# First head's loads over two DMA queues, later loads held, four zero matmuls behind the first sums

## The edit

The first head's loads go over the queues of two engines (SyncE and ScalarE), `both_raw` first; the loads of the second head wait until those of the first head have landed. The rounding and scaling of the second head move on ScalarE from ahead of the first exponentials to behind the first and the third of them. The first head's `q_low` moves from VectorE to GpSimd, and its `k_low` moves on VectorE from ahead of the mask rows to behind them. TensorE runs 12 zero matmuls at the start in place of 16, and 4 more behind the first sums of bits; its wait for the identity moves from the start to the first transposes.

```diff
--- before.py
+++ after.py
@@ -54,7 +54,7 @@
     PAIRS = HEADS // 2
     SLOTS = 2 * TILES
     UNITS = HEADS * TILES
-    WARMING = 16
+    WARMING, KEEPING = 12, 4
     BATCH = 2
     DC = PAIRS // BATCH
     UP_CHUNKS, _, UP_COLS = w_up.shape
@@ -293,12 +293,13 @@
                 sp.wait_ge(attended, h - 3)
                 load_values(h - 2, n)
 
+        sp.dma_start(both_raw[0][0:D, :], q_t[0][0:D, :]).then_inc(both_loaded[0], 16)
         load_queries(0, 0)
-        load_keys(0, 0)
         sp.dma_start(proj_sides[0:D, :], proj[0:D, 0, 0:BIT_ROWS]).then_inc(proj_loaded, 16)
-        sp.dma_start(proj_sides[D:P, :], proj[D:P, 1, 0:BIT_ROWS]).then_inc(proj_loaded, 16)
         sp.dma_start(proj_pairs[:, :], proj[0:D, 2, 0:BIT_ROWS]).then_inc(proj_loaded, 16)
-        load_both(0, 0)
+        sp.wait_ge(both_loaded[0], 32)
+        sp.wait_ge(q_loaded[0], 16)
+        sp.wait_ge(k_loaded[0], 16)
         load_both(1, 1)
         load_queries(1, 1)
         load_keys(1, 1)
@@ -408,6 +409,7 @@
                     cut_keys(h + 1, 1 - n, SLOTS * pair + (s - LAG_NORM + 1) if begun or n else None)
 
         pool.wait_ge(pool_consts, 1)
+        cut_queries(0, 0)
         pool.wait_ge(q_low, 1)
         pool.wait_ge(k_low, 1)
         slots(0, 0, False)
@@ -524,6 +526,10 @@
                 if bringing:
                     bring_first(pair, s, 2 * begun, transpose_bank(0))
                 exponentials(pair, s, bringing)
+                if not begun and s == 0:
+                    scale_keys(0, 1)
+                if not begun and s == 2:
+                    round_queries(0, 1)
                 if i == GROUP and not last:
                     scale_keys(pair + 1, n)
                 if i == TILES - 1 and not last:
@@ -533,6 +539,9 @@
                 if begun >= 2 and s == 2:
                     round_x(pair)
 
+        act.dma_start(both_raw[0][D:P, :], k_t[0][D:P, :]).then_inc(both_loaded[0], 16)
+        act.dma_start(proj_sides[D:P, :], proj[D:P, 1, 0:BIT_ROWS]).then_inc(proj_loaded, 16)
+        act.dma_start(k_raw[0][:, :], k_t[0]).then_inc(k_loaded[0], 16)
         act.wait_ge(warm_ready, 1)
         nc.scalar.activation(warm[:, 1:2], warm[:, 0:1], ACT.Exp)
         act.wait_ge(mask_zeros[0], 3)
@@ -541,8 +550,6 @@
         nc.scalar.activation(k_main[0][:, :], k_raw[0][:, :], ACT.Copy, scale=SCALE).then_inc(k_high, 1)
         act.wait_ge(q_high, 1)
         high_of(q_mask[0][D:P, :], q_main[0][D:P, :].bitcast(F32)).then_inc(high_moved[0], 16)
-        scale_keys(0, 1)
-        round_queries(0, 1)
         slots(0, 0, False)
         slots(1, 1, False)
         with act.Fori(2, PAIRS - 1) as pair:
@@ -639,10 +646,6 @@
         nc.vector.memset(first_floor[0:BITS, :], -1.0).then_inc(dve_consts, 1)
         dve.wait_ge(dve_consts, 2)
 
-        dve.wait_ge(q_high, 1)
-        nc.vector.tensor_tensor(q_main[0][0:D, :], q_raw[0][0:D, :], q_main[0][0:D, :].bitcast(F32),
-                                ALU.subtract).then_inc(q_low, 1)
-
         def take_bits(h, n):
 
             dve.wait_ge(bits_summed, h + 1)
@@ -722,15 +725,15 @@
                 if begun >= 2 and s == TILES - 1:
                     split_low(pair)
 
-        dve.wait_ge(k_high, 1)
         dve.wait_ge(mask_zeros[0], 3)
-        nc.vector.scalar_tensor_tensor(k_mask[0][D:P, :], k_raw[0][D:P, :], SCALE, k_main[0][D:P, :].bitcast(F32),
-                                       ALU.mult, ALU.subtract).then_inc(k_low, 1)
         take_bits(0, 0)
         dve.wait_ge(first_bits_summed, 1)
         nc.vector.tensor_scalar(q_mask[0][0:BIT_ROWS, :].rearrange("p (j k) -> p j k", j=2),
                                 bank[0:BIT_ROWS, 2:4, 0:HALF], first_floor[:, :], first_scale[:, :],
                                 ALU.is_gt, ALU.mult).then_inc(bits_moved[0], 16)
+        dve.wait_ge(k_high, 1)
+        nc.vector.scalar_tensor_tensor(k_mask[0][D:P, :], k_raw[0][D:P, :], SCALE, k_main[0][D:P, :].bitcast(F32),
+                                       ALU.mult, ALU.subtract).then_inc(k_low, 1)
         dve.wait_ge(mask_zeros[1], 3)
         slots(0, 0, False)
         slots(1, 1, False)
@@ -837,6 +840,8 @@
                 pe.wait_ge(normalised, SLOTS * pair + (u + 1))
             if not first:
                 pe.wait_ge((copied_first, copied_second)[j], SLOTS * pair + u)
+            if first:
+                pe.wait_ge(pool_consts, 1)
             for c in range(GROUP):
                 k = GROUP * j + c
                 done = nc.tensor.transpose(transpose_bank(j)[:, c * P:(c + 1) * P],
@@ -909,13 +914,14 @@
         pe.wait_ge(warm_ready, 2)
         for c in range(WARMING):
             mm(score_bank(0, 0), warm_tile[:, 0:P], warm_tile[:, 0:HALF], start=True, stop=True)
-        pe.wait_ge(pool_consts, 1)
         pe.wait_ge(proj_loaded, 48)
         sum_bits(0, 0, 0, False)
         for j in two:
             done = mm(bank[0:BIT_ROWS, 2 + j, 0:HALF], proj_pairs[:, :],
                       both_raw[0][0:D, j * HALF:(j + 1) * HALF], start=True, stop=True)
         done.then_inc(first_bits_summed, 1)
+        for c in range(KEEPING):
+            mm(score_bank(0, 0), warm_tile[:, 0:P], warm_tile[:, 0:HALF], start=True, stop=True)
         slots(0, 0, False)
         slots(1, 1, False)
         with pe.Fori(2, PAIRS - 1) as pair:
```

## The computation

```python
q, k, v: (2, 8, 768, 64); proj: (64, 6)
q_bits = (q @ proj > 0); k_bits = (k @ proj > 0)          # 6 bits a row: its bucket
mask = (bucket of q)[:, None] == (bucket of k)[None, :]
scores = where(mask, q @ k.T / sqrt(64), -1e9)
attn = exp(scores - max); attn = attn / (attn.sum() + 1e-9)
x = attn @ v                                              # heads side by side: (1536, 512)
h = maximum(maximum(x @ w1, x @ w2), x @ w3)              # 512 -> 768
x = h @ w_out                                             # 768 -> 512
g = clamped quadratic gate of (x @ w_in)                  # 512 -> 2048
out = g @ w_out2                                          # 2048 -> 512
```

## Baseline

| what | before |
|---|---|
| time, median of 3 runs | 715.86 us (714.96 to 716.75) |
| the profiled execution's own time / its span | 715.69 / 713.9 us |
| TensorE busy over the span | 697.2 us (98%) |
| VectorE / ScalarE / GpSimd busy | 406.0 / 315.8 / 393.8 us |
| granted TensorE clock, mean | 0.993 |
| granted clock, 6 to 8 us / 8 to 10 us | 1.00 / 0.63 |
| granted clock, 10 to 12 us / 14 to 16 us / 16 to 18 us | 0.50 / 0.66 / 1.00 |
| TensorE busy from 0 to 40 us (sum of the stretches) | 29.82 us |
| DMA moved in the first 16 us | 3.81 MB, mean 238 GB/s, at most 407 GB/s |

### Profiler output for the unedited kernel

The page is one execution under the profiler, slowest core; times in us unless marked ns, Lnnn a source line. Parts: engine busy times, 40 slices in busy tenths (PEclk is TensorE's granted clock), DMA queues, the critical chain, the costliest instruction groups (busy, mean ns, idle before and its releaser), DMA issues.

```text
span 713.9 us, 12506 instructions
## 1 busy us (share of the span) xinstructions
PE 697.2 (98%) x3988; PEld 602.4 (84%) x3988; DVE 406.0 (57%) x734; ACT 315.8 (44%) x614; POOL 393.8 (55%) x451
## 2 busy tenths in 40 slices
PE   7799999999999999999999999999999999999997
PEld 5576666666666699999999999989999999999996
DVE  4878998989988544522444444424452244444443
ACT  4777787887786411111333334321111133333432
POOL 3776877777675824424755455362442475554541
PEclk8999999999999999999999999999999999999999
DMA  7335334433512221102121222333110212112202
GB/s 232 88 95 152 100 93 129 139 93 100 144 49 102 63 83 44 44 22 82 62 72 59 60 82 63 104 95 125 44 44 22 81 53 79 59 59 73 74 15 88
DMA packets 25115, 58.30 MB, mean 82 GB/s; under 512 B 3476, under 2 KB 5524, under 8 KB 25096
## 3 DMA queue, kind: packets, MB, share of 16 engines
q1 hardware_dynamic: 23368, 54.92, 25.3%
q10 hardware_dynamic: 1728, 3.15, 1.2%
HBM read 51.40 MB, written 3.15 MB: 76 GB/s over the span
## 4 chain that ended last, share of the span: by engine, by line
PE 87%; DVE 7%; issue 3%; DMA 1%; SPq 0%; DVEq 0%; POOL 0%; ACT 0%
PE bank L933 22%; PE bank L935 22%; PE bank L934 22%; PE bank L872 7%; PE bank L842 5%; PE bank L889 4%; PE bank L892 3%; DVE pt L662 2%; DVE k_mask L652 2%; DVE minus_max L704 2%; PE bank L829 1%; DVE x_low L697 1%; DMA q_mask<-k_mask 1%; PE bank L858 1%; DMA both_raw<-k_t 0%
## 5 line engine op out<-in xcount | busy, mean ns | idle before, releaser
L355 POOL TENSOR_TENSOR gate_cell<-identity 1x1 f32<-1x1 f32 x145 | 29.7, 205 | 291.1 <-PE bank L935 233.2
L430 POOL TENSOR_TENSOR ring_low<-ring_raw,ring_high 128x512 fp32r<-128x512 f32 (+2 forms) x52 | 106.0, 2038 | 4.3
L498 ACT ACTIVATE weights<-bank,minus_max 128x768 f32<-128x768 f32 x96 | 86.6, 902 | 41.0 <-DVE minus_max L704 36.1
L704 DVE TENSOR_REDUCE minus_max<-bank 128x1 f32<-128x768 f32 x96 | 91.6, 954 | 20.0 <-PE bank L892 19.1
L395 POOL TENSOR_SCALAR weights<-weights,row_inv,row_uniform 128x768 f32<-128x768 f32 x96 | 97.2, 1019 | 0.0
L933 PE MATMUL bank<-x_high,ring_high 128*128 x288 | 96.4, 335 | 0.0
L935 PE MATMUL bank<-x_high,ring_low 128*128 x288 | 96.4, 335 | 0.0
L934 PE MATMUL bank<-x_low,ring_high 128*128 x288 | 96.3, 335 | 0.0
L935 PE MATMUL bank<-y_high,ring_low 128*128 128x384 f32 x256 | 86.2, 337 | 0.0
L933 PE MATMUL bank<-y_high,ring_high 128*128 128x384 f32 x256 | 86.2, 337 | 0.0
L934 PE MATMUL bank<-y_low,ring_high 128*128 128x384 f32 x256 | 86.0, 336 | 0.0
(11 more groups left out here) (96 smaller groups left out, 1340.1 us busy)
## 6 DMA issues: line engine op xcount, KB each, us to landing
ring_raw<-w_up SPq DMA_DIRECT2D x12, 768.0 KB, 4.5
ring_raw<-w_in SPq DMA_DIRECT2D x32, 256.0 KB, 2.7
out_raw<-w_out SPq DMA_DIRECT2D x32, 256.0 KB, 2.7
q_raw<-q_t SPq DMA_DIRECT2D x16, 384.0 KB, 4.6
k_raw<-k_t SPq DMA_DIRECT2D x16, 384.0 KB, 5.5
both_raw<-q_t SPq DMA_DIRECT2D x16, 192.0 KB, 3.2
both_raw<-k_t SPq DMA_DIRECT2D x16, 192.0 KB, 3.4
v_raw<-v_r SPq DMA_DIRECT2D x16, 192.0 KB, 2.4
```

What stands on the lines that cost most here:

```text
L430: nc.gpsimd.tensor_tensor(ring_low[n][:, 0:cols], ring_raw[n][:, 0:cols], ring_high[n][:, 0:cols].bitcast(F32), ALU.subtract).then_inc(rin ...
L498: nc.scalar.activation(weights[:, i, :].rearrange("p (j k) -> p j k", j=2), bank[:, 2 * (i % 2):2 * (i % 2) + 2, 0:HALF], ACT.Exp, bias=mi ...
L704: nc.vector.tensor_reduce(minus_max[:, s:s + 1], bank[:, 2 * (i % 2):2 * (i % 2) + 2, 0:HALF], AX.XY, ALU.max, negate=True).then_inc(max_r ...
```

## Measured

The kernel needs nearly the same time, 0.28% more.

The change makes the kernel slower: a median of 717.97 us (716.46 to 719.07, 20 runs) against 715.76 us (714.70 to 717.59, 20 runs), a ratio of 1.0028 with a 95% interval of 1.0022 to 1.0035. The forecast was 713.5 us. The 20 runs of the change lie in two groups of ten, 716.46 to 717.75 us and 718.19 to 719.07 us, and the profiled execution is one of the slower ten.

A forecast was written before the change was run, and what follows sets the result against it. The prediction took the serial chain before the first score as the bound: 5.9 + 1.74 + 1.08 + 1.00 is about 9.8 us, first score near 10.0. That is 2.3 us earlier, all taken off the end: 713.5 us, range 712.2 to 715.2.

The forecast's parts named there:

- Only the start can change: Whole kernel: from about 40 us on, the chain that ended last is TensorE back to back, so only earlier time can change.
- What the first score saves comes off the end, 2.3 us: Start to end of kernel: the first score starts 2.3 us earlier, and the total time falls by 2.3 us.
- The last small load lands near 5.3 us and the sums end near 5.9: First loads: with both_raw first on two queues, the last small load lands near 5.3 us; sums end near 5.9, not 8.36.
- The query sums at full clock take 1.3 us: Query sums before the first score: about 1.3 us in place of 2.52, from 0.30 us a full-speed zero matmul.
- VectorE then sets the pace, 1.74 + 1.08 + 1.00 us, and the first score starts near 10.0: VectorE after the sums: keys' bits 1.74, queries' mask rows 1.08, k_low 1.00 us; first score near 10.0 us.
- The moved ScalarE work gives only part back; q_high near 17, the cuts to 20.8: Second head's preparation: q_high near 17 us in place of 13.7, GpSimd's two 1.81 us cuts ending about 20.8; part given back.
- the normalising 1.8 us earlier: After the second head's scores begin, about 2.6 us earlier than 23.55: the normalising comes about 1.8 us earlier.
- The way to be slower (clock falls, ScalarE's operations and late cuts push the second head back), 717.0 us: Clock falls before first score (1.2 us); moved ScalarE operations (1.7 us), late cuts delay second head: about 717.0 us; slower 0.08.

## Afterwards

### Why the prediction was wrong

**The main cause.** The change moves ScalarE's scaling and rounding for the second head from ahead of the first exponentials to between them. GpSimd gets the rounded queries at 20.6 us in place of 13.7, and its two cuts of 1.8 us each (the subtractions that leave the remainders of queries and keys), which lay hidden at 13.88 and 18.03, run back to back from 20.72 to 24.44, just where the second head's scores and the first normalising want their results. The first normalising starts at 25.26 us in place of 22.89. ScalarE's new order put alone into the kernel before costs 1.2 us (716.89 against 715.67 us, ratio 1.0018, 1.0009 to 1.0027). The change with the old order back took 716.87 us, and its ratio is no longer clearly different from 1 (1.0007, 0.9996 to 1.0018, against 1.0022 to 1.0035 for the whole change).

**The second cause** is the cut from 16 to 12 zero matmuls at the start. With 16 put back into the change the kernel took 716.42 us in place of 717.97 (1.0007, 0.9998 to 1.0016), so this gives back as much as ScalarE's order does; in its profiled execution the first sums ran at full clock, the first score came at 11.38 in place of 12.77, and the first normalising at 23.55 in place of 25.26. It is called the second because 12 zero matmuls put alone into the kernel before have no clear cost (1.0003, 0.9991 to 1.0015), where ScalarE's order has one.

Both delay the same thing, and the traces fit that: every profiled execution above 718 us has its first normalising at 25.1 to 25.3 us, every one below 717 us at 23.6 or earlier. But the two do not add. With both put back the kernel took 716.76 us and is still slower than the kernel before (1.0015, 1.0004 to 1.0025). In its profiled execution, the slowest of eleven, ScalarE stood until 14.94 us for keys of the second head whose loads the change holds back. How the 2.2 us divide stays open, as does what the order of the loads, the hold, the move of `q_low` to GpSimd or the 4 zero matmuls do alone: none of them was measured by itself.

Point by point:

- *Only the start can change:* right. At the first product with v of the steady stretch the lag is 2.88 us, and the spans differ by 3.0. *What the first score saves comes off the end, 2.3 us:* wrong. Six kernels of the experiments had the first score 0.6 to 0.95 us earlier than before in their profiled executions, and none was faster; all six ran the second head's first scores at half clock (0.98 us a pair in place of 0.59).
- *The last small load lands near 5.3 us and the sums end near 5.9:* wrong, and the first step that failed. `both_raw` went first, but `proj_pairs`, also needed by the sums, landed only at 6.90, 4.39 us after its issue at 2.51. Ahead of it stood 1152 KB of large loads on the two queues; in the kernel before, with 768 KB ahead of it, it landed 2.4 us after its issue, at 5.3. The sums ended at 7.81, 0.55 us earlier than before and not 2.5.
- *The query sums at full clock take 1.3 us:* the size was nearly right, the condition was not. They took 2.77 us in the profiled execution, and 1.47 with 16 zero matmuls back. The forecast took it for granted that 12 would raise the clock as 16 had; the 12 took 4.21 us, and the first sums behind them 0.87 in place of 0.53. That 1.3 came near 1.47 is luck: it was taken from 0.30 us for a zero matmul at full speed, but that is a mean of the start, most of it at half clock: 12 took 4.21 us there, 0.35 each, and 2.25 us, 0.19 each, at full clock ahead of the second head. A query sum at full clock took 0.37, about twice that.
- *VectorE then sets the pace, 1.74 + 1.08 + 1.00 us, and the first score starts near 10.0:* the terms were right (1.74, 1.06, 0.97), and `k_low` did come last, but the sum began too early, and in the profiled execution TensorE set the pace: VectorE stood 0.88 us for the query sums at half clock. The first score came at 12.77 us, later than before. Even at full clock, with 16 zero matmuls back, it came at 11.38. Putting `k_low` back in front did not help (12.79), since it then ran against a cut of GpSimd.
- *The moved ScalarE work gives only part back; q_high near 17, the cuts to 20.8:* the mechanism was seen, and under-sized, and this is the step that turned the gain into a loss. The two operations come on top of the late first score, the rounded queries (q_high) came at 20.56 and the cuts ended at 24.44. The forecast had the normalising 1.8 us earlier; it was 2.4 us later. That the cuts also stop VectorE's row statistics, which the normalising needs, was missing altogether: that instruction took 1.54 us in place of 0.17.
- *The way to be slower (clock falls, ScalarE's operations and late cuts push the second head back), 717.0 us:* this is in kind what happened, at 717.97 us. It was given 8 chances in 100, although what kept it away, 5.3 us for the last load, is when that load landed in the kernel before, with 384 KB less ahead of it.

The half clock at the second head is real but not the main thing. With 12 more zero matmuls in the gap ahead of it the first pair of score matmuls went from 0.98 to 0.59 us, and the kernel still took 717.41 us, since the first transposes waited for the normalised tile until 26.16 us. (Its half clock came later, between 36 and 44 us; the kernel before has one between 36 and 40.) The half clock at the second head may be what is left when either cause is taken out: the five profiled executions with an early first normalising and half clock at the second head took 716.45 to 716.94 us, the kernel before, at full clock there, 715.69. That the clock makes this difference is not shown: no run holds it in one of these five.

### What to carry to other kernels

When loads are put in a new order, follow every operand of the first consumer, the small ones too: here a load of 8 KB landed 4.39 us from its issue with 1152 KB of large loads ahead of it on two queues, and 2.4 us with 768 KB ahead. When work moves between two instructions of one engine, ask what the next engine does with its result: two operations of 0.8 us on ScalarE cost little there and moved 3.6 us of GpSimd's work from a hidden place onto the chain. And a saving in the first microseconds is worth only what reaches the next wait; here six kernels brought the first score ahead of the 12.30 us of before in their profiled executions, and none of them was measurably faster.

### What the runs showed of the hardware

**VectorE standing still beside GpSimd.** A statistics instruction on 128x3 elements takes 0.17 us alone. When it was issued at 22.91 us, beside GpSimd's subtraction of 22.63 to 24.43, it took 1.54 us and ended at 24.45. With `k_low` moved beside another such subtraction (7.04 to 8.84), it took 1.69 us in place of 0.96. VectorE's maxima, read from PSUM, kept their 0.96 us beside GpSimd's work. The Trainium skill, in "SBUF — State Buffer", section "Who interferes with whom", says that VectorE and GpSimd share one pair of SBUF ports under an exclusive lock, and that, of two instructions that need the pair, the one that comes second is blocked for the whole instruction of the other. These rows agree.

**The same start at two clocks.** With 12 zero matmuls at the start, three profiled executions of the changed start ran the first sums in 0.87 us and two in 0.53, and the kernel before with 12 took 0.53; with 16, all four profiled executions took 0.53 (the change with 16, with ScalarE's order back as well, the kernel before, and that with ScalarE's order alone). The times fit in part: the change ran from 716.46 to 719.07 us, the change with 16 zero matmuls from 715.71 to 716.75. But the change with 16 and ScalarE's old order reached 718.79 us with its sums at 0.53, so a long time alone does not tell a slow start.

**The granted clock at the start of a trace.** In the changed kernel's trace it reads 1.00 from 8 to 16 us, while a pair of score matmuls takes 0.65 us on the chain (from 13.75), as at a granted 0.51 from 24 to 28 us (0.64 from 25.61); at full clock a pair takes 0.35 (from 45.09). There the durations are to be trusted, and the column is not.
